# Moving casts, exponentials and subtractions of ACT and DVE within the first batch's last sums

**Profiler page.** One profiled execution on the slowest core, in us unless ns is written; L12 is line 12 of the kernel. 1 busy time (PEld: TensorE's weight loads), 2 busy tenths in 40 slices (PEclk: granted clock), 3 DMA queues, 4 the chain that ended last, 5 costly groups with the idle time before them and its releaser, 6 DMA issues.

```text
span 1425.9 us, 22980 instructions
## 1 busy us (share of the span) xinstructions
PE 1414.8 (99%) x8374; PEld 1156.8 (81%) x8374; DVE 955.8 (67%) x1713; ACT 701.9 (49%) x1370; POOL 43.6 (3%) x38
## 2 busy tenths in 40 slices
PE   8999999999999999999999999999999999999999
PEld 6677878787878878888998888888888888888887
DVE  6887778787878778777576545845467455854553
ACT  5776666667666665754343223622245223722243
POOL 1120000000000000000000000000000000000000
PEclk9999999999999999999999999999999999999999
DMA  9788777687876756579697554764556644756145
GB/s 370 233 293 305 255 256 272 234 280 244 271 259 215 269 185 228 185 262 346 242 366 261 199 225 163 264 254 177 220 208 252 237 167 177 283 222 237 60 133 192
DMA packets 107774, 338.61 MB, mean 237 GB/s; under 512 B 26000, under 2 KB 37392, under 8 KB 97936
## 3 DMA queue, kind: packets, MB, share of 16 engines
q1 hardware_dynamic: 107520, 336.57, 66.7%
q10 hardware_dynamic: 144, 0.59, 0.1%
HBM read 282.59 MB, written 54.53 MB: 236 GB/s over the span
## 4 chain that ended last, share of the span: by engine, by line
PE 97%; DMA 1%; DVE 1%; ACT 0%; issue 0%; SPq 0%; ACTq 0%; DVEq 0%
PE banks L313 27%; PE banks L314 26%; PE banks L315 26%; PE banks L856 4%; PE banks L858 4%; PE banks L857 4%; PE banks L689 2%; DMA qT<-q_T 1%; PE banks L646 1%; PE banks L670 1%; PE banks L723 1%; PE banks L704 1%; PE banks L654 0%; DMA x_operands_wide_raw<-x1T_scratch 0%; ACT w_out_ring L1056 0%
## 5 line engine op out<-in xcount | busy, mean ns | idle before, releaser
L313 PE MATMUL banks<-g_high,w_out_ring 128*128 128x512 f32 x1152 | 458.9, 398 | 0.3 <-DVE g_low L1805 0.3
L314 PE MATMUL banks<-g_low,w_out_ring 128*128 128x512 f32 x1152 | 451.2, 392 | 0.0
L315 PE MATMUL banks<-g_high,w_out_ring 128*128 128x512 f32 x1152 | 449.3, 390 | 0.0
L313 PEld LDWEIGHTS banks<-g_high,w_out_ring 128*128 128x128 f32 x1152 | 216.4, 188 | 68.8 <-issue 30.8
L1322 ACT ACTIVATE g<-g,small 128x512 f32<-128x512 f32 x144 | 117.6, 817 | 294.8 <-DVE g L1801 294.2
L315 PEld LDWEIGHTS banks<-g_high,w_out_ring 128*128 128x128 f32 x1152 | 216.7, 188 | 47.7
L314 PEld LDWEIGHTS banks<-g_low,w_out_ring 128*128 128x128 f32 x1152 | 217.0, 188 | 34.9
L313 PE MATMUL banks<-x_operands_wide,w_in_first 128*128 128x512 f32 x448 | 174.3, 389 | 0.0
L314 PE MATMUL banks<-x_operands_wide,w_in_first 128*128 128x512 f32 x448 | 174.3, 389 | 0.0
L315 PE MATMUL banks<-x_operands_wide,w_in_first 128*128 128x512 f32 x448 | 174.3, 389 | 0.0
L1805 DVE TENSOR_TENSOR g_low<-g,g_high 128x512 fp32r<-128x512 f32 x144 | 99.1, 689 | 49.0 <-ACT g_high L1326 49.0
(11 more groups left out here) (186 smaller groups left out, 2064.3 us busy)
## 6 DMA issues: line engine op xcount, KB each, us to landing
w_out_ring<-w_out_parts_scratch SPq DMA_DIRECT2D x272, 512.0 KB, 4.2
w_in_first<-w_in_operands_scratch SPq DMA_DIRECT2D x28, 1792.0 KB, 7.3
w_in_ring<-w_in SPq DMA_DIRECT2D x32, 1024.0 KB, 7.6
qT<-q_T SPq DMA_DIRECT2D x16, 576.0 KB, 8.5
x1T_scratch<-out_store SPq DMA_DIRECT2D x9, 1024.0 KB, 5.7
v_rows<-v_rows SPq DMA_DIRECT2D x8, 1024.0 KB, 6.6
w_out_parts_scratch<-w_out_ring SPq DMA_DIRECT2D x16, 512.0 KB, 5.8
w_out_parts_scratch<-w_out_stage SPq DMA_DIRECT2D x16, 512.0 KB, 8.8
```

Source lines behind the costliest of these rows:

```text
L313: nc.tensor.matmul(out, high, rhigh, start=first, stop=False)
L314: nc.tensor.matmul(out, high, rlow, start=False, stop=False)
L315: return nc.tensor.matmul(out, low, rhigh, start=False, stop=last)
```

**Old kernel.**

| | us |
|---|---|
| median of 3 runs (lowest to highest) | 1428.64 (1427.92 to 1429.48) |
| the profiled execution, its own time | 1427.71 |
| its span, first to last instruction | 1425.9 |
| PE busy / DVE / ACT / POOL | 1414.8 / 955.8 / 701.9 / 43.6 |
| mean granted clock of TensorE | 0.999 |

**Reference program.**

```python
# per batch and head: 32 packed rows attend to 576 keys, then 576 queries attend to the 32 packed rows
p_packed = softmax(scale * p @ k.T) @ v
out      = softmax(scale * q @ p_packed.T) @ p_packed        # (8, 8, 576, 64)
x = out as (4608 tokens, 512)
h = x @ w_in;  x = (h - tanh(h)) @ w_out                     # 2048 hidden features
h = x @ w_in2; x = (s * max(h, 0)**2 + b) @ w_out2
```

**Modification.** Both engines' orders around `plain(9)` to `plain(15)` are written in another way. No instruction is added or taken away, and PE's and POOL's programs are the same. On ACT the casts of `w_out1` blocks 2 and 3 move from among tanh 9 to 11 to behind `copy_t1(2)`, alternating with the casts of g blocks 2 and 3; `exp1(2)` stands behind tanh 11, `exp1(3)` behind tanh 15, and the casts of g blocks 0 and 1 around tanh 12. On DVE M's last low part stands before `minus_plain(9)`, and `minus_plain(12)` between the low parts of g blocks 0 and 1.

```diff
             copy_s1(1, 1)
             tanh_plain(8)
             high_w_out1(0)
+            tanh_plain(9)
             high_w_out1(1)
-            tanh_plain(9)
+            tanh_plain(10)
+            tanh_plain(11)
+            exp1(2)
+            high_g1(0)
+            tanh_plain(12)
+            high_g1(1)
+            tanh_plain(13)
+            tanh_plain(14)
+            tanh_plain(15)
+            exp1(3)
+            copy_t1(2)
             high_w_out1(2)
-            tanh_plain(10)
-            exp1(2)
-            tanh_plain(11)
+            high_g1(2)
             high_w_out1(3)
-            exp1(3)
-            high_g1(0)
-            high_g1(1)
-            for e in range(3 * PLAIN, 4 * PLAIN):
-                tanh_plain(e)
-            high_g1(2)
             high_g1(3)
-            copy_t1(2)
             m_round(2)
...
             minus_plain(7)
             m_low(2)
             minus_plain(8)
+            m_low(3)
             minus_plain(9)
-            m_low(3)
             max1(2)
             minus_plain(10)
             minus_plain(11)
             max1(3)
             low_g1(0)
+            minus_plain(12)
             low_g1(1)
-            for e in range(3 * PLAIN, 4 * PLAIN):
+            for e in range(13, 4 * PLAIN):
                 minus_plain(e)
```

**After the run.**

| us | before | after |
|---|---|---|
| median of 14 runs each (lowest to highest) | 1428.55 (1426.33 to 1429.48) | 1426.04 (1425.05 to 1427.17) |
| span of the profiled execution | 1425.9 | 1423.3 |
| PE busy / POOL busy | 1414.8 / 43.6 | 1412.6 / 44.6 |
| mean granted clock | 0.999 | 1.0 |

What follows compares the result with a forecast made beforehand. PE was taken as the bound, idling before `transpose1(2)` and then running at a lower clock. Gains of 3.25 + 1.48 less new waits of 1.40 and 1.12 gave 2.2 us: 1426.4 us, 8-in-10 range 1424.6 to 1428.6.

Steps and rivals of the forecast that it cites:

- Step 1: Before `transpose1(2)`: PE's 3.25 us wait goes and its clock stays up, worth 1.48 us more, 4.73 us in all.
- the clock's term: Behind `transpose1(2)`: PE's work takes 3.38 us at 2.4 GHz instead of 4.86 at the lower clock, a gain of 1.48.
- Step 2: Low parts of g 2 and 3: DVE and POOL take turns, so DVE's `m_round(2)` starts at 42.57 against 42.53 before.
- the collision: At 39 to 43 us: POOL's `w_out1` subtractions and DVE's low parts block each other; without it `m_round(2)` would start at 41.24.
- Step 3: Two new PE waits, released by ACT: 1.40 us before `packed_t(2)` and 1.12 us before `scores2(2)`.
- The sum: Up to `pair(4)`: 3.25 + 1.48 - 1.40 - 1.12 = 2.2 us gained, taken as lasting.
- No collision: Rival at 39 to 43 us: POOL and DVE do not hinder each other; gain 3.5 us, 1425.1; chance 0.16.
- The clock falls at the new waits: Rival at PE's waits of 1.4 and 1.1 us: the clock drops, 1.5 us go again, 1427.9; chance 0.07.
- Given back later: Rival on later `w_out1` loads: they take their time whatever PE does, so the gain is lost, 1428.6; chance 0.08.
- The keys come late: Rival at `scores1(2, 0)`, now due at 43.26: keys landing 12 us after issue cost 3.2 us, 1429.6; chance 0.04.
- ACT's strand does not bind: Rival at the two new PE waits: neither occurs, gain 4.7 us, 1423.9; chance 0.03.

Runs made afterwards that it cites:

- the two orders that avoid it, at opposite ends: The change with casts of g 2, 3 before `w_out1` 2, 3: ratio 0.9977; or with those of `w_out1` behind tanh 13 and 14: 0.9964.
- ACT's order alone: ACT's order of the change with DVE's order of the kernel before: stretch 19.88 us, ratio 0.9991 to the kernel before.
- two more edits: On the change, casts of `w_out1` 2, 3 behind tanh 13, 14, and `place_packed` ahead of `w_out1` 5 (0.9964) or of `w_out1` 4 and 5 (0.9965).
- The two kernels with `place_packed` first: The change with `place_packed` directly behind `copy_s1(2, 0)`: ratio 0.9987; the same plus casts of `w_out1` 2, 3 behind tanh 13, 14: 0.9973.

**Why the prediction was right.**

**Step 1** held. The wait before `transpose1(2)` went to nothing and the clock stayed up. The 3.38 us for transposes and `second(0)` at the upper clock measured 3.28 (40.10 - 36.82), so the clock's term was 4.86 - 3.28 = 1.58 in place of 1.48; by itself it measured 1.54.

**Step 2** held to a few hundredths. Against the last sum's matmul, `m_round(2)` was predicted 42.57 - 36.37 = 6.20 us behind it and came at 6.19. That the collision is its cause, and not ACT's queue, is shown by the two orders that avoid it, at opposite ends.

**Step 3** held. The forecast counted each wait by starts, as the step that PE needs beyond what it needs without a wait. By starts the first is (49.45 - 43.51) - 4.52 = 1.42 us against the 1.40 forecast, and the second (52.35 - 49.45) - 1.70 = 1.20 against 1.12: both a little longer than forecast. The profile's 1.27 and 1.06 are the same waits, counted from the end of PE's last work. One link of this step was wrong and cost nothing: DVE's transposes do not "follow PE" but M's low parts, as the prediction's own numbers say (those done at 54.0, PE's score products by about 53.1).

**The sum**, 2.2 us, stands against 3.25 + 1.58 - 1.42 - 1.20 = 2.21 by the measured terms, and 2.17 in the stretch. That it is so near is in part luck: the clock's term was 0.10 larger than forecast and the two waits together 0.10 longer. The medians differ by 2.51 us; the rest, 0.3, is within the spread of the runs. The two spans differ by 2.6 = 2.17 of the stretch - 0.32 of the later start + 0.75 behind `pair(4)` (1367.93 and 1367.18 us to the end). The last two lie in parts where nothing was changed; behind `pair(4)`, where all kernels here are alike, the profiles reach from 1367.2 to 1369.6 us, but for that of ACT's order alone with 1372.4.

**The rivals.** "No collision" did not happen, but was priced at a gain of 3.5 us; made to happen, it gave 3.50 of stretch (21.60 - 18.10). "The clock falls at the new waits": it did not, with 1.27 and 1.06 us. "Given back later": no profile shows it, and in every kernel the gain in time by its ratio lies within 1 us of the gain in the stretch. But the reason given against it did not hold: with the change the DMA share is 1.01 from 39.75 to 43.10, where it was 0.77. "The keys come late": the first half of them, the one that `scores1(2, 0)` needs, was issued at 34.53 and landed 7.3 us later, at 41.8, against 8.0 us before; PE took it at 43.51 without a wait. How late it may be was not tried. "ACT's strand does not bind" was wrong here, and needed two more edits to become true: then the stretch was 4.79 us shorter, against the 4.7 it was priced at.

I also said that nothing lies in the way between `scores2(2)` and `pair(4)`. PE has no wait there with the change, but the strand over M's low parts, DVE's transpose and ACT's copy has only 0.54 us of slack. The two kernels with `place_packed` first used it up.

**What to carry to other kernels.**

Before moving work on one engine, look at what the moved instruction releases on a third: here a cast on ACT starts a POOL subtraction of 1.3 us, and whichever DVE subtraction of two SBUF operands then comes up waits for it, and the next the other way. A wait that goes is replaced by the next strand's slack, so walk that strand to its end before claiming the gain. And a helper's cast that nobody needs soon belongs in gaps where its engine waits for PE anyway, not in front of a chain that PE waits for.

**What the runs showed of the hardware.**

A DVE subtraction of two SBUF operands and a POOL subtraction that are up at once ran in turns in every profile of this place: the blocked DVE one ended 0.54 to 0.55 us behind POOL, the blocked POOL one 1.13 to 1.17 behind DVE (1.14 in the earlier trace rows). That is some 0.13 to 0.17 less than its full 0.68 and 1.30. The profile shows it as a longer duration of the blocked instruction, not as a wait. The rule of the Trainium skill weighed in the prediction ("SBUF — State Buffer", section "SBUF: two separate sides") gives the turns; by the full lengths `m_round(2)` would, as an estimate, have come 0.4 us later than it did.

TensorE's granted clock fell to its lower level with idle times of 3.09 and 2.76 us (a mean of 0.52 and 0.55 over the 3.35 us behind them) and stayed up through idle times of 1.27 and 1.06 us with 1.84 us of work between them, and through a gap filled with products of zeros (0.39 us idle at its end).
